# A kernel's tail with a ring place loaded earlier, sums behind the product over tokens, and eight mixing banks

**Profiler page.** The page is one execution under the profiler, slowest core; times in us unless marked ns, Lnnn a source line. Parts: engine busy times, 40 slices in busy tenths (PEclk is TensorE's granted clock), DMA queues, the critical chain, the costliest instruction groups (busy, mean ns, idle before and its releaser), DMA issues.

```text
span 789.6 us, 15711 instructions
## 1 busy us (share of the span) xinstructions
PE 734.6 (93%) x5993; PEld 692.1 (88%) x5993; DVE 495.6 (63%) x1375; ACT 370.8 (47%) x903; POOL 411.5 (52%) x439
## 2 busy tenths in 40 slices
PE   3999979999899999999999999999999999996976
PEld 3888879999899899999999999999999999992652
DVE  5889858777777647776767477867553454424313
ACT  4777855555547355555455364646432223211112
POOL 4344466565648655566567364748475577610000
PEclk9999989999999999999999899999999999998995
DMA  4434413323333323333333223342123454689966
GB/s 100 103 90 110 108 38 93 91 81 89 79 91 93 91 79 91 91 94 91 105 81 87 56 53 91 92 105 73 61 61 113 132 172 150 193 300 357 400 272 240
DMA packets 96506, 96.65 MB, mean 122 GB/s; under 512 B 61296, under 2 KB 61296, under 8 KB 96432
## 3 DMA queue, kind: packets, MB, share of 16 engines
q1 hardware_dynamic: 96432, 95.66, 40.1%
HBM read 90.84 MB, written 4.79 MB: 121 GB/s over the span
## 4 chain that ended last, share of the span: by engine, by line
PE 69%; DVE 14%; ACT 5%; POOL 4%; issue 4%; DMA 4%; SPq 0%; POOLq 0%; DVEq 0%
PE mb L1169 45%; PE yb L1041 5%; PE xb L1087 4%; PE zb L1060 4%; DMA ring_b<-in_moe_w 2%; DVE ptl L826 2%; POOL xl L620 2%; DVE prob L820 2%; ACT prob L671 2%; DVE kl L788 2%; DVE qs L784 2%; DMA stage<-in_moe_w_in 1%; PE zb L1265 1%; PE xb L1021 1%; PE mb L1209 1%
## 5 line engine op out<-in xcount | busy, mean ns | idle before, releaser
L1169 PE MATMUL mb<-xh,wih 128*128 128x288 f32 x512 | 160.1, 313 | 8.7 <-DVE xl L837 4.3
L1169 PE MATMUL mb<-gh,woh 128*128 128x288 f32 x512 | 157.3, 307 | 2.9 <-DVE x2t L909 2.9
L1169 PE MATMUL mb<-xl,wih 128*128 128x288 f32 x512 | 152.6, 298 | 0.0
L1169 PE MATMUL mb<-xh,wil 128*128 128x288 f32 x512 | 152.6, 298 | 0.0
L630 POOL TENSOR_TENSOR gl<-hid,gh 128x288 fp32r<-128x288 f32 x128 | 114.8, 903 | 69.5 <-ACT gh L710 68.4
L1169 PE MATMUL mb<-gh,wol 128*128 128x288 f32 x512 | 150.8, 294 | 0.0
L1169 PE MATMUL mb<-gl,woh 128*128 128x288 f32 x512 | 150.8, 294 | 0.0
L902 DVE SCALAR_TENSOR_TENSOR hid<-gate,mb 128x288 f32<-128x288 f32 x128 | 57.5, 451 | 110.7 <-ACT gate L716 109.4
L671 ACT ACTIVATE prob<-prob,m_row 64x576 f32<-64x576 f32 (+4 forms) x160 | 96.4, 604 | 61.3 <-DVE m_row L806 60.9
L647 POOL TENSOR_TENSOR wol<-stage,woh 128x512 fp32r<-128x512 f32 x64 | 82.6, 1290 | 73.3 <-DVE woh L778 73.3
L716 ACT ACTIVATE gate<-mb 128x288 f32<-128x288 f32 x128 | 52.5, 410 | 145.2 <-PE mb L1169 144.7
(11 more groups left out here) (174 smaller groups left out, 1453.3 us busy)
## 6 DMA issues: line engine op xcount, KB each, us to landing
stage<-in_moe_w_in SPq DMA_DIRECT2D x64, 256.0 KB, 3.0
stage<-in_moe_w_out SPq DMA_DIRECT2D x64, 256.0 KB, 2.7
ring_a<-in_moe_w SPq DMA_DIRECT2D x16, 1024.0 KB, 7.9
ring_b<-in_moe_w SPq DMA_DIRECT2D x14, 1024.0 KB, 11.4
cum_b<-cum_dram SPq DMA_DIRECT2D x32, 288.0 KB, 3.8
qk_in<-in_q SPq DMA_DIRECT2D x32, 144.0 KB, 3.1
qk_in<-in_k SPq DMA_DIRECT2D x32, 144.0 KB, 3.4
v_in<-in_v SPq DMA_DIRECT2D x32, 128.0 KB, 3.2
```

Source lines behind the costliest of these rows:

```text
L1169: ins = mm(bank[:, 0:HALF], a[:, t, P * (j % 4):P * (j % 4) + P], x[:, t, cols], start=(i == 0), stop=(i == 11))
```

**Timings so far.**

| | before |
|---|---|
| time, median of 3 | 790.36 us |
| the profiled execution's own time | 791.36 us |
| span of its trace | 789.6 us |
| PE busy | 734.6 us (93%) |
| DVE busy | 495.6 us (63%) |
| ACT busy | 370.8 us (47%) |
| POOL busy | 411.5 us (52%) |
| GB/s moved, last seven of 40 slices of the span | 150, 193, 300, 357, 400, 272, 240 |
| GB/s from 704.5 to 709.3 us | 45 |
| PE's waits before the score matmuls (L1041), 60 to 690 us | 2.6 us for POOL's kl, 2.3 us for DVE's m_row |

**Reference program.**

```python
# q, k, v: (4, 8, 576, 64)   w_in: 512 x 2048   w_out: 2048 x 512
cum = np.cumsum(np.log(np.clip(f, 0.0001, 1.0)), axis=-1)
scores = scale * (q @ k.T) + cum[:, :, :, None] - cum[:, :, None, :]
attn = softmax(where(causal, -1e9, scores)) @ v        # -> x, 2304 x 512
h = x @ w_in
x = (h * (1.0 / (1.0 + np.exp(-1.702 * h)))) @ w_out
# phi: 512 x 32 slots; w1: 8 x 512 x 1024; w2: 8 x 1024 x 512
logits = x @ phi
d = np.exp(logits - logits.max(0, keepdims=True)); d /= d.sum(0, keepdims=True) + 1e-09
slot_input = (d.T @ x).reshape(8, 4, 512)
for e in range(8):
    slot_out[e] = np.maximum(slot_input[e] @ w1[e], 0.0) @ w2[e]
c = np.exp(logits - logits.max(1, keepdims=True)); c /= c.sum(1, keepdims=True) + 1e-09
out = c @ slot_out
```

**Patch.**

- The feed-forward tiles are placed anew, so that ring place 6 lies over tiles that are free before the last eight units; its load waits for the last splits instead of the last unit.
- The last place's load waits for the third PE step of the tail, which is now the product over tokens. The sums' matmul, and the division, come behind it; memsets and selector copies move on VectorE, and the token weights of the last batch are finished later.
- Filler matmuls (7 and 16, 128 x 128, into a bank that isn't in use) stand in the waits of the maxima; the last token tile is turned among them.
- The mixing uses eight PSUM banks and 20 output buffers (in three ring places), and one semaphore counts the stores.
- In the batches' order, the next head's first scores stand behind two units instead of one on TensorE, and behind one instead of none on VectorE and GpSimd's list.

```diff
@@ -66,6 +66,7 @@
 RING = 4
 SOFTMAX_AT = (8, 9, 10, 11, 18, 19, 20, 21)
 SOFTMAX_EXP = 13
+BUSY = (7, 16)
 INV_SQRT_D = DIM ** -0.5
 MASKED = 1e9
 GATE = 1.702
@@ -212,14 +213,14 @@
         late = at(s != 1, "pv", s - 2)
         if engine == "pe":
             steps += (pt(0) + f() + pt(1) + f() + score(1) + score(2) + f() + pt(2) + qk + f() + score(3)
-                      + f() + pt(3) + f() + early + f() + pv_first + pv + f(2))
+                      + f() + pt(3) + f(2) + early + pv_first + pv + f(2))
         elif engine == "act":
             steps += (pt(0) + score(0) + f() + pt(1) + f() + score(1) + f() + pt(2) + qk + f() + score(2)
                       + dup + pt(3) + f() + score(3) + f() + norm
                       + (early_x + f() + pv + xs[3] if s == 0 else f() + pv) + f(2))
         else:
             steps += (f() + vsplit + pt(0) + f() + score(1) + pt(1) + late + f() + score(2) + pt(2)
-                      + qk + f() + score(3) + pt(3) + dup + f() + norm + early + f()
+                      + qk + f() + score(3) + pt(3) + dup + f() + norm + f() + early
                       + (early_x + f() + pv + xs[3] if s == 0 else f()) + f(2))
     return steps
 
@@ -267,13 +268,14 @@
         xl = sb("xl", [P, KM, SEQ], F32R, mlp_mem)
         wih = sb("wih", [P, KM, QF], F32R, mlp_mem)
         wil = sb("wil", [P, KM, QF], F32R, mlp_mem)
+        stage = sb("stage", [P, 2, QF], F32, mlp_mem)
+        hid = sb("hid", [P, RING, HALF], F32, mlp_mem)
+        gate = sb("gate", [P, RING, HALF], F32, mlp_mem)
+        sb("gap", [P, 256], F32, mlp_mem)
         woh = sb("woh", [P, FT, MODEL], F32R, mlp_mem)
         wol = sb("wol", [P, FT, MODEL], F32R, mlp_mem)
-        stage = sb("stage", [P, 2, QF], F32, mlp_mem)
         gh = sb("gh", [P, FT, SEQ], F32R, mlp_mem)
         gl = sb("gl", [P, FT, SEQ], F32R, mlp_mem)
-        hid = sb("hid", [P, RING, HALF], F32, mlp_mem)
-        gate = sb("gate", [P, RING, HALF], F32, mlp_mem)
         x2t = sb("x2t", [P, KM, SEQ], F32, mlp_mem)
 
 
@@ -328,7 +330,7 @@
         ox = sb("ox", [P, P], F32, tail_b)
         so4 = sb("so4", [P, MODEL], F32R, tail_b)
         tail_b.close()
-        NOUT = 8
+        NOUT = BATCH * QT
 
         room = x2last[:, :, :].rearrange("p i n -> p (i n)")
         hx = room[:, 0:512].rearrange("p (e n) -> p e n", e=2)
@@ -337,7 +339,7 @@
 
         ring = ring_a + ring_b + [ring_x[:, :]]
         NR = len(ring)
-        obuf = ring_a[0][:, :].rearrange("p (i n) -> p i n", i=NOUT)
+        obuf = [ring_a[t // 8][:, MODEL * (t % 8):MODEL * (t % 8) + MODEL] for t in range(NOUT)]
 
         cum_dram = nc.dram_tensor("cum_dram", (BATCH * HEADS, SEQ), F32).ap()
 
@@ -350,6 +352,7 @@
         ybf = yb[:, :, :].rearrange("p a n -> p (a n)")
         qk_ps = xbf[:, QK_AT:QK_AT + SEQ]
         pv_ps = xbf[:, PV_AT:PV_AT + SEQ]
+        mix_ps = [zb[:, 0, :], zb[:, 1, :], mb[:, 0, :], mb[:, 1, :], xb[:, 0, :], xb[:, 1, :], yb[:, 0, :], yb[:, 1, :]]
         last_logits = yb[:, 0, 0:QT * SLOTS].rearrange("p (i n) -> p i n", i=QT)
         last_tokens = [zb[:, 0, :], zb[:, 1, :], xb[:, 0, :], xb[:, 1, :], yb[:, 1, :]]
 
@@ -362,7 +365,7 @@
         c_dma = [sem(f"c_dma{i}") for i in range(2)]
         w_dma = [sem(f"w_dma{i}") for i in range(2)]
         e_dma = [sem(f"e_dma{i}") for i in range(NR)]
-        out_dma = [sem(f"out_dma{i}") for i in range(NOUT)]
+        out_dma = sem("out_dma")
 
         const_made = sem("const_made")
         ident_zero = sem("ident_zero")
@@ -546,9 +549,12 @@
                     sp.wait_ge(unit_done, m * U_MLP + U_MLP - 8)
                     load_expert(4)
                     load_expert(5)
+                    sp.wait_ge(w_lo, BATCH * 32)
+                    sp.wait_ge(g_lo, BATCH * 32 + RING)
+                    load_expert(6)
 
                     sp.wait_ge(unit_done, m * U_MLP + U_MLP)
-                    for e in range(6, NR - 1):
+                    for e in range(7, NR - 1):
                         load_expert(e)
 
             sp.dma_start(f_sb, f.rearrange("b h s -> (b h) s")).then_inc(f_in, 16)
@@ -560,7 +566,7 @@
             sp.wait_ge(cum_out, 16)
             run(step, sp, "sp")
 
-            sp.wait_ge(t_pe, 4)
+            sp.wait_ge(t_pe, 3)
             load_expert(NR - 1)
             for e in range(NR, 2 * EXPERTS):
 
@@ -571,10 +577,8 @@
             for t in range(BATCH * QT):
                 b, i = t // QT, t % QT
                 sp.wait_ge(mixed_out[t % 2], t // 2 + 1)
-                sp.dma_start(out[SEQ * b + P * i:SEQ * b + P * i + QW[i], :], obuf[0:QW[i], t % NOUT, :]
-                             ).then_inc(out_dma[t % NOUT], 16)
-            for i in range(NOUT):
-                sp.wait_ge(out_dma[i], 16 * ((BATCH * QT - 1 - i) // NOUT + 1))
+                sp.dma_start(out[SEQ * b + P * i:SEQ * b + P * i + QW[i], :], obuf[t][0:QW[i], :]).then_inc(out_dma, 16)
+            sp.wait_ge(out_dma, 16 * BATCH * QT)
 
 
         @block.gpsimd
@@ -748,9 +752,7 @@
             nc.scalar.copy(so4[:, :], yb[:, 1, :]).then_inc(t_act, 1)
             for t in range(0, BATCH * QT, 2):
                 act.wait_ge(mixed, t + 1)
-                if t >= NOUT:
-                    act.wait_ge(out_dma[t % NOUT], 16 * (t // NOUT))
-                nc.scalar.copy(obuf[:, t % NOUT, :], zb[:, 0, :]).then_inc(mixed_out[0], 1)
+                nc.scalar.copy(obuf[t], mix_ps[t % 8]).then_inc(mixed_out[0], 1)
 
 
         @block.vector
@@ -922,40 +924,34 @@
             dve.wait_ge(l_kept, 2 * BATCH)
 
             nc.vector.tensor_reduce(gmax[:, :], gm[:, :, :].rearrange("p b s -> p s b"), AX_X, ALU.max).then_inc(t_dve, 1)
-            nc.vector.memset(x2last[64:P, 4, :], 0.0)
-
-            for i in range(4):
-                ins = nc.vector.tensor_copy(sel4[32 * i:32 * i + 32, :], ident[32 * i:32 * i + 32, 32 * i:32 * i + 32])
-            ins.then_inc(sel_made, 1)
             dve.wait_ge(t_pe, 1)
             nc.vector.tensor_reduce(smax[:, :], zb[0:SLOTS, 0, 0:P], AX_X, ALU.max).then_inc(t_dve, 1)
             dve.wait_ge(t_dve, 2)
             nc.vector.tensor_scalar(dmax[:, :], ident[0:SLOTS, 0:SLOTS], smax[:, 0:1], None, ALU.mult).then_inc(t_dve, 1)
+            nc.vector.memset(x2last[64:P, 4, :], 0.0)
             dve.wait_ge(t_pe, 2)
             nc.vector.tensor_tensor(ew[:, :, :], logits[:, :, :],
                                     zb[:, 1, 0:SLOTS].unsqueeze(1).broadcast_to([P, BATCH * QT, SLOTS]),
                                     ALU.subtract).then_inc(t_dve, 1)
-            dve.wait_ge(token_out, 1 + BATCH * QT)
-
-            nc.vector.memset(mb[:, :, 0:256], 0.0)
-            nc.vector.memset(yb[:, 0, 0:P], 0.0)
+
+            for i in range(4):
+                ins = nc.vector.tensor_copy(sel4[32 * i:32 * i + 32, :], ident[32 * i:32 * i + 32, 32 * i:32 * i + 32])
+            ins.then_inc(sel_made, 1)
             dve.wait_ge(t_act, 1)
             nc.vector.tensor_reduce(es4[:, 0, :], ew[:, :, :].rearrange("p t s -> p s t"), AX_X, ALU.add).then_inc(t_dve, 1)
             dve.wait_ge(t_dve, 5)
             nc.vector.tensor_copy(es4[:, 1:4, :], es4[:, 0, :].unsqueeze(1).broadcast_to([P, 3, SLOTS])).then_inc(t_dve, 1)
-            dve.wait_ge(t_pe, 3)
+            token_max(BATCH - 1)
+            token_sub(BATCH - 1)
+            dve.wait_ge(t_pe, 4)
             nc.vector.tensor_scalar(den[:, :], zb[:, 0, 0:1], EPS, None, ALU.add).then_inc(t_dve, 1)
             dve.wait_ge(t_dve, 7)
             nc.vector.reciprocal(rden[:, :], den[:, :]).then_inc(t_dve, 1)
-            token_max(BATCH - 1)
-            token_sub(BATCH - 1)
-            token_sum(BATCH - 1)
-            token_eps(BATCH - 1)
-            token_inv(BATCH - 1)
-            token_weights(BATCH - 1)
             dve.wait_ge(t_dve, 8)
-            dve.wait_ge(t_pe, 4)
             nc.vector.tensor_scalar(part[:, :], xb[:, 0, :], rden[:, 0:1], None, ALU.mult).then_inc(t_dve, 1)
+
+            nc.vector.memset(mb[:, :, 0:256], 0.0)
+            nc.vector.memset(yb[:, 0, 0:P], 0.0)
             dve.wait_ge(t_pe, 5)
             nc.vector.tensor_copy(slot_t[:, :, :], xb[:, 1, 0:KM * SLOTS].rearrange("p (t s) -> p t s", t=KM)).then_inc(t_dve, 1)
 
@@ -977,7 +973,10 @@
                     zb[:, 1, 0:P].rearrange("p (j n) -> p j n", j=4)[:, :, 0:PER_EXPERT].unsqueeze(2).broadcast_to(
                         [P, KM, 4, PER_EXPERT])).then_inc(down_trc, 1)
 
-            split_c(0)
+            token_sum(BATCH - 1)
+            token_eps(BATCH - 1)
+            token_inv(BATCH - 1)
+            token_weights(BATCH - 1)
             for e in range(EXPERTS):
                 dve.wait_ge(up_tr, e + 1)
                 if e >= 2:
@@ -985,6 +984,8 @@
                 nc.vector.tensor_copy(hxt[:, e % 2, :, :], zb[:, 0, 0:256].rearrange("p (c n) -> p c n", c=2)).then_inc(up_trc, 1)
                 if e:
                     keep_result(e - 1)
+                else:
+                    split_c(0)
```

(52 more changed lines are left out.)

**Estimate beforehand.** The prediction took the expert weights' transfers to bound the stretch where most of the change acts. It summed 5 us from earlier transfers, 4.3 from mixing and 0.5 from the scores, about 10 us, to 780.4 us, range 777.5 to 784.

**Outcome.** The kernel now needs 1.0% less time.

The changed kernel takes 781.37 us (median of 4, 781.16 to 784.39), the kernel before 790.29 us: a ratio of 0.9897, 95% interval 0.9872 to 0.9921, about 8.9 us less. The forecast was 780.4, range 777.5 to 784. The profiled execution took 781.35 us, its span is 779.6 against 789.6. One execution of the kernel with the scores put back (1167.94 us, granted clock 0.56) and one of the kernel before that ran beside it (1316.57 us, 0.84) were in a slow state, and are left out of every figure here.

A forecast was written before the change was run, and what follows sets the result against it.

The forecast's parts named there:

- Step 1: Tail, experts: the last expert's product waits 16.88 us for its weights' transfer, so arithmetic counts only where it starts transfers sooner.
- Step 2: Tail, weight transfers: expert 6's early load fills the hole before the last unit; the tenth place's and later transfers come 5 us sooner.
- Step 3: Tail, product over tokens: starts 3.2 us sooner, runs about 4.5 us; the sums behind it cost the experts about 1 us.
- Step 4: Tail, product over tokens: filler matmuls may lift the clock and cut its 6.81 us to about 4.5 us.
- Step 5: Mixing at the end: with eight banks copies take less than the stores' 11.8 us; about 14.7 us in all, 4.3 saved.
- Step 6: Batches: scores moved by a unit touch waits of 2.6 and 2.3 us; 0.5 us gained.
- The way to slower that was feared: Batches: later scores delay each next head's softmax some 0.5 us, 14 us for 28 heads, giving 794 us; slower 0.04.

**Why the prediction was right in its time and wrong in a cause.**

The time was forecast at 780.4 us and measured at 781.37 (790.29 before, ratio 0.9897, interval 0.9872 to 0.9921).

**The main cause.** The largest share is the tail's front: the product over tokens now runs ahead of the sums, so the ring's tenth place, which the weights' queue waits for, and the first expert both come sooner. With the sums alone put ahead of the product again, the kernel took 786.38 us, and the product that reads the last weights started 57.8 us behind the start of the last post step (the last 24 logit matmuls ahead of the tail), against 54.7 in the changed kernel and 58.1 before. With the whole front put back it took 786.79 us and 59.5 us (1.6 of them one product at the low clock). In both the tenth place was released some 17 us behind that step and not 12 to 13. Two paths share these 3.4 us: TensorE's idle time for weights fell from 2.6 to 0.5 us, and earlier weights alone could have gained no more than that 2.6; at least 0.8 us is TensorE's own chain, whose first expert starts 3.1 us sooner. The runs don't part the two further. The rest of the gain is the mixing's eight banks (2.0 us) and the order of the scores (1.0 to 1.6 us).

**Step 1: the last product waits 16.88 us for its weights, so arithmetic counts only where it starts a transfer sooner.** Right that it waits, before and after; the 16.88 us were misread. They run from the issue of the last load to its landing, and TensorE worked through all but 1.46 us of them. The transfers bound the tail by 2.6 us, not by 17: TensorE's own chain lay right behind them.

**Step 2: loading the fourth expert's first matrix early fills the hole before the last unit, and with the product's earlier end all transfers come 5 us sooner.** Wrong in the first part, though that hole (49 GB/s in the trace of before from 704.5 to 709.3 us, not 45) is filled. With that matrix loaded behind the last unit again the kernel took 781.67 us, and the last weights came 54.5 us behind the last post step, with the early load 54.7: no gain beyond the scatter of about 1 us. With the early load the queue runs dry some 13 us behind that step, with 68 GB/s in the lowest slice; without it the queue never falls under 380 GB/s. The 5 us were the product's earlier end, 724.45 to about 719, taken for the shift of every transfer behind it. The tenth place's load went out 3.7 us sooner, counted from the last post step. The place behind the tenth was issued 21.31 us behind the post step before and 18.3 to 19.7 with the new front, and the last weights came 3.4 to 4.6 us sooner. With the whole front as before, the early load only lengthened the wait: four slices of 1 us at 0 GB/s.

**Step 3: the product starts 3.2 us sooner and runs in 4.5 us, and the division behind it costs 1 us.** The product took 4.43 us, as forecast, and the division cost some 0.7. The start came 1.4 us sooner in the profile of the changed kernel (8.77 us behind the post step against 10.17), since TensorE ran the turns of the last tokens there at a lower clock (0.81 granted over the stretch), and 2.5 us sooner where it didn't (7.72). Without the filler matmuls it came 3.0 us sooner (7.17), close to the forecast: the filler stands in the product's way by 0.55 us. Putting the product first matters twice: it no longer waits 2 us for reduction and matmul (715.49 to 717.64 us in the kernel before), and it stays close behind the filler. With the sums first TensorE waited, the granted clock fell to 0.61 over the product, and it took 7.32 us.

**Step 4: the filler brings the clock up.** Right for the product (4.43 us), worth nothing in all. TensorE then waits some 3 us with few matmuls for the division, and the first expert runs at a granted clock of 0.54, close to the lower of its two levels (1.2 GHz of 2.4), in 3.43 us. Without filler the product took 6.20 and the first expert about 1.9, at 1.00 behind the same 3 us, and the last weights came at 54.24 us. So the low stretch moved from one stage to the next; why it fell on the first expert isn't shown. The Trainium skill, "TensorE: Matmul & The Clock Gate", Part 1, says that the throttled state is the default and that activity releases it; the trace agrees for the product (1.00 behind the filler, 0.72 without it).

**Step 5: eight mixing banks make the copies quicker than the stores, saving 4.3 us.** Right in kind, too large. From the last weights to the end it took 24.06 us before and 21.06 after; with two banks 23.45. The copies were done by 770.4 us, the last store was issued at 776.93 and the end came at 779.6. My sum had 11.8 us of stores at 400 GB/s and 1.5 for the last landing; it was 12.2 of issues and 2.7. With two banks each product stood behind a copy (0.81 and 0.58 to 0.69 us in turn), since the program makes it wait for the copy out of its bank. The Trainium skill, "PSUM — Partial Sum Buffer", on bank collisions, has the reason for that wait: two engines may not be in one bank of the same partitions at once. No run here leaves the wait out.

**Step 6: the order of the scores, 0.5 us.** Right in sign, too small. From 130 to 690 us the 3.6 us of waits before the scores are gone, and waits for x2t, the feed-forward layer's output tile that VectorE writes, rose by 2.0. Eight profiles give 1.6 us as they are. With the clock's wandering drops taken off, but not the drop of 1.7 us that came with the new order in every profile, they give 1.0. The way to slower that was feared, a softmax late by 0.5 us for every head, didn't show: with the scores put back the kernel took 783.16 us, more and not less.

**Why the sum still came out.** I had 5 + 4.3 + 0.5; the two profiles differ by 3.4 + 3.0 + 2.2, and by 1.4 more that lie ahead of the eleventh head, where six profiles of the same code differ by 1.7 us. The errors of the terms cancelled: the total was right in part by luck.

**Left open.** Whether issue or transfer sets the pace of the stores wasn't tried: 20 issues took 357 to 958 ns each, none waiting for a copy behind 770.4. Nor was the product ahead of the sums without the maxima's reordering tried alone, nor a kernel with the product first and only the tenth place's load held back, which would part the release from TensorE's own chain.

**What to carry to other kernels.**

When a ring of buffers feeds a saturated queue, don't add up the holes: find the release that comes last against the bytes behind it. Filling an earlier hole here only made the queue wait at that release. And ask how long the consumer idles for the transfer: the time from issue to landing (16.88 us) isn't its wait (1.46), and a faster queue can gain only the wait. Put work whose end frees a buffer ahead of work that merely comes before it in the formula. Filler that lifts the clock of one stage can leave the slow stretch to the next, as here; measure both stages, and what the filler itself delays. Whether filler over all the waits would have paid wasn't tried.

**What the hardware showed unasked.**

The granted clock drops for some us in the midst of dense work. In the kernel before, TensorE was busy 19.88 of 20 us and yet had 0.83. In the changed kernel the stretch from 120 to 140 has 0.91, but there it stands behind a wait of 1.8 us for VectorE's hid. Busy time by stretch, before, then changed:

```profile
440.00:460.00 20.00, 19.88 (x141) 19.43 (x141) 6.50 (x19) 7.87 (x20) 8.02 (x9) 0.83 0.27 66
```

```profile
120.00:140.00 20.00, 18.19 (x131) 17.82 (x129) 14.81 (x42) 9.95 (x25) 10.69 (x12) 0.91 0.29 81
```

The losses behind 120 us add up to 3.4 to 6.8 us in the eight profiles. The drop at 120 to 140 stands in all six profiles with the new order of the scores and in neither with the old, and so does the single wait of 1.8 us before it; the old order has two waits there, of 1.1 to 1.2 and 0.5 us, and 1.00 from 120 to 140. That the wait brings the drop is likely by this, but wasn't tried. The other drops stand in some runs and not in others. A difference of 2 us between two profiles can be one such drop, which is why the stages were compared and not the spans.
